# Two token blocks of a dense mixture read back and made into operands before the sparse mixture ends; rows kept in the sparse order, output scattered

**Profile.** How to read it: one execution, slowest core, us unless ns; L and a number is a source line. 1 busy time by engine, 2 the same in 40 slices (tenths; PEclk the granted TensorE clock), 3 DMA queues, 4 the chain that set the end, 5 groups by cost and what they waited for, 6 DMA issues and landing times.

```text
span 1237.5 us, 23533 instructions
## 1 busy us (share of the span) xinstructions
PE 1167.0 (94%) x8563; PEld 1120.7 (91%) x8564; DVE 696.4 (56%) x1125; ACT 539.5 (44%) x1110; POOL 600.9 (49%) x733
## 2 busy tenths in 40 slices
PE   8999579999999866899998999999999999999999
PEld 7888469999999766899997999999999999999998
DVE  8998644443344265555553556566556556556554
ACT  5677425454444343443443434434434434434431
POOL 5476213354322134377683686774653653653610
PEclk9999889999999967999998999999999999999999
DMA  7886422443342130211312131156110010010002
GB/s 244 285 259 231 162 61 87 151 163 118 123 163 90 34 127 1 84 33 60 100 47 81 35 101 62 43 185 212 64 52 26 27 52 26 27 52 26 27 1 77
DMA packets 64732, 117.58 MB, mean 95 GB/s; under 512 B 8368, under 2 KB 41648, under 8 KB 64640
## 3 DMA queue, kind: packets, MB, share of 16 engines
q1 hardware_dynamic: 55936, 92.94, 22.8%
q0 software_dynamic: 5248, 18.68, 4.6%
q10 hardware_dynamic: 3456, 4.72, 1.0%
HBM read 93.71 MB, written 22.61 MB: 94 GB/s over the span
## 4 chain that ended last, share of the span: by engine, by line
PE 82%; DVE 4%; ACT 3%; issue 3%; DMA 2%; POOL 1%; ACTq 0%; SPq 0%; POOLq 0%; DVEq 0%
PE bank L1111 20%; PE bank L1112 19%; PE bank L1113 19%; PE bank L1033 3%; PE bank L1045 3%; PE bank L1035 3%; PE bank L1047 3%; PE bank L1046 3%; PE bank L1034 3%; PE bank L1056 2%; DVE x_sums L1982 1%; PE bank L935 1%; PE bank L1020 1%; PE bank L1107 1%; DMA acc<-y_rows 0%
## 5 line engine op out<-in xcount | busy, mean ns | idle before, releaser
L1111 PE MATMUL bank<-x_hi,a_hi 128*128 128x256 f32 x960 | 276.8, 288 | 23.9 <-POOL x_lo L794 10.1
L1113 PE MATMUL bank<-x_hi,a_lo 128*128 128x256 f32 x960 | 274.5, 286 | 0.0
L1112 PE MATMUL bank<-x_lo,a_hi 128*128 128x256 f32 x960 | 274.4, 286 | 0.0
L1111 PE MATMUL bank<-quad_hi,act_hi 128*128 128x384 f32 x768 | 258.5, 337 | 0.0
L1112 PE MATMUL bank<-quad_lo,act_hi 128*128 128x384 f32 x768 | 257.9, 336 | 0.0
L1113 PE MATMUL bank<-quad_hi,act_lo 128*128 128x384 f32 x768 | 257.6, 335 | 0.0
L1111 PEld LDWEIGHTS bank<-x_hi,a_hi 128*128 128x128 f32 x960 | 186.0, 194 | 27.1 <-issue 18.7
L751 POOL TENSOR_TENSOR a_lo<-a_sums,a_hi 128x256 fp32r<-128x256 f32 x176 | 130.1, 756 | 139.8 <-ACT a_hi L1454 138.8
L2057 DVE SCALAR_TENSOR_TENSOR acc<-bank,pw,acc 128x384 f32<-128x384 f32 x168 | 103.5, 616 | 162.6 <-PE bank L1113 162.6
L1113 PEld LDWEIGHTS bank<-x_hi,a_lo 128*128 128x128 f32 x960 | 186.6, 194 | 0.0
L1112 PEld LDWEIGHTS bank<-x_lo,a_hi 128*128 128x128 f32 x960 | 186.5, 194 | 0.0
(11 more groups left out here) (251 smaller groups left out, 2100.3 us busy)
## 6 DMA issues: line engine op xcount, KB each, us to landing
inputs<-qka SPq DMA_DIRECT2D x24, 512.0 KB, 4.7
w1q<-w1b SPq DMA_DIRECT2D x16, 768.0 KB, 4.6
w_in<-w2b SPq DMA_DIRECT2D x16, 768.0 KB, 4.7
w_raw<-w1a SPq DMA_DIRECT2D x7, 1536.0 KB, 7.0
w_raw<-w2a SPq DMA_DIRECT2D x7, 1536.0 KB, 6.8
x_ops<-stage SPq DMA_DIRECT2D x30, 256.0 KB, 2.3
inputs<-gated SPq DMA_DIRECT2D x24, 256.5 KB, 3.2
vin<-v SPq DMA_DIRECT2D x24, 256.0 KB, 4.8
```

The source lines that it names most:

```text
L1111: pe.matmul(o, hi, x_hi, start=first, stop=False, skip_group_check=True)
L1112: pe.matmul(o, hi, x_lo, start=False, stop=False, skip_group_check=True)
L1113: return pe.matmul(o, lo, x_hi, start=False, stop=True, skip_group_check=True)
```

**Old kernel.**

- median of 3 runs: 1245.04 us (1240.99 to 1247.8)
- the profiled execution's own time: 1239.68 us
- its span: 1237.5 us, mean granted clock 0.974
- TensorE matmuls: 1167.0 us busy (94%), 8563 of them
- VectorE, ScalarE, GpSimd: 56%, 44%, 49% busy
- time the last sparse hidden tile is turned: 410.95 us, the one before 401.36 us (the chain)
- last scatter to `y_rows`: issued at 429.3 us; 27 scatters, 994 ns each on GpSimd
- load of block 0 from `y_rows`: 432.89 us, 6.00 us in the chain
- TensorE waiting for a ring row load: 6.1 us, once

**Computes.**

```python
x = attention(q, k, v, alpha)          # (4, 768 tokens, 8 heads x 48) -> x of 3072 x 384
# sparse mixture: every token goes through the one expert it is nearest to
expert_idx = argmax(normed(x) @ normed(emb).T / tau)        # 8 experts
for e in range(8):
    mask = expert_idx == e
    out[mask] = gate[mask, None] * (relu(x[mask] @ w1[e]) @ w2[e])     # 384 -> 1024 -> 384
# dense mixture: every token goes through all 4 experts
p = domain_probs / (domain_probs.sum(-1, keepdims=True) + 1e-09)
for e in range(4):
    out2 += p[:, e:e + 1] * (relu(x2 @ w1b[e]) @ w2b[e])               # x2 is out, 384 -> 1024 -> 384
```

**Change tried.** The rows of the sparse result are no longer put at their tokens' own places but in the order of the sparse tiles without gaps, so the first 768 rows are complete long before the stage ends. Each token's mixture shares and number go to `row_table` by 24 small scatters at the same places, and are read back as `row_share`.
In the sparse stage block 0 is loaded before tile 15 and block 1 before tile 21, by a DMA of ScalarE's queue. TensorE turns their rows between the steps of the tiles, ScalarE copies them out, and GpSimd makes the 15 operands of each, three a tile. Those of block 0 stay in SBUF; those of block 1 are stored in `x_ops` and loaded again after the first dense product. The sums, roundings and low parts of blocks 0 and 1 on VectorE and ScalarE in the dense stage go away. The scratch for these operands lies in the place of the second half expert's weights, whose load waits until they are made.
The output is scattered by GpSimd, one tile of 128 rows at a time, where SyncE stored two tiles with one plain DMA. The ring of rows for block 3 is turned in unit 9 instead of 8. The diff, cut:

```diff
+STAGE_AT = {3: 4, 4: 7, 5: 11, 6: 13, 7: 15, 8: 15, 9: 15, 10: 18, 11: 22, 12: 25, 13: 30}
+SHARE = E2 + 1
+FIRST_TURN, SECOND_TURN = 15, 21
...
-        x_ops = nc.dram_tensor("x_ops", (BLOCKS, 2, P, OPS * THIRD), F32).ap()
+        x_ops = nc.dram_tensor("x_ops", (GROUPS * BLOCKS - 1, 2, P, OPS * THIRD), F32).ap()
+        row_table = nc.dram_tensor("row_table", (TOKENS, SHARE), F32).ap()
...
         @block.sync
...
             last_tile = sp.value_load(last_i[0:1, 0:1], min_val=NT - 1, max_val=TILES - 1)
             sp.wait_ge(scattered, last_tile * 16 + 16)
-            for i in range(3):
-                sp.dma_start(acc[:, 2 * i:2 * i + 2, :], rows(2 * i, 2)).then_inc(rows_loaded[i], 16)
-            for i in range(2):
-                sp.dma_start(acc[:, SUBS + 3 * i:SUBS + 3 * i + 3, :], rows(SUBS + 3 * i, 3)).then_inc(rows_loaded[3 + i], 16)
             quad_second(0)
+            sp.wait_ge(first_made, BLOCKS * OPS)
+            sp.wait_ge(first_stored[0], 16 * (OPS + 1) // 2)
             quad_first(1)
-            sp.wait_ge(x_low_first, lows_before(2)[0])
-            sp.wait_ge(x_low_last, lows_before(2)[1])
             quad_second(1)
...
                 if q == 5:
-                    for i in range(SUBS, GT):
+                    for i in range(SUBS, SUBS + 3):
                         load_ring(i)
                 quad_second(q)
+                if q == 5:
+                    for i in range(SUBS + 3, GT):
+                        load_ring(i)
                 if q <= 7:
                     upto = STAGE_AT[2 * q - 1] - 1
...
-                if q == 8:
-                    for i in range(0, SUBS, 2):
-                        store(UNITS // 2 - 2, i, 2)
-                if q == 9:
-                    for i in range(0, SUBS, 2):
-                        store(UNITS // 2 - 1, i, 2)
-            for i in range(0, SUBS, 2):
-                store(UNITS - 2, i, 2)
-            for i in range(0, SUBS - 2, 2):
-                store(UNITS - 1, i, 2)
-            for i in range(SUBS - 2, SUBS):
-                store(UNITS - 1, i, 1)
-            for i in range(3):
-                sp.wait_ge(out_stored[i], 16 * SUBS // 2)
-            sp.wait_ge(out_stored[3], 16 * (SUBS // 2 + 1))
+            for i in range(GROUPS * BLOCKS):
+                sp.wait_ge(out_stored[i], 16 * SUBS)
...
         @block.gpsimd
...
+                x, i = k // OPS, STAGED[k % OPS]
+                m, at = k % OPS, ORDER.index(i)
+                a, b, c, d = ((w1_places if x < BLOCKS else stage_sum)[:, n, :] for n in range(4))
+                done, before = (first_made, k) if x < BLOCKS else (staged, k - BLOCKS * OPS)
+                if x == 0:
+                    high, low = x_hi[0][:, at, :], x_lo[0][:, at, :]
+                elif x == 1:
+                    pair = w1_places[:, 4:6, :] if m % 2 == 0 else spare_pair
+                    high, low = pair[:, 0, :].bitcast(F32R), pair[:, 1, :].bitcast(F32R)
+                else:
+                    high, low = stage[:, k % 2, 0, :], stage[:, k % 2, 1, :]
+
+                def make(o, in0, in1, how):
                     pool.wait_ge(stage_order, piece.now())
-                    pool.tensor_tensor(o, m, n, how).then_inc(stage_order, piece.one())
+                    pool.tensor_tensor(o, in0, in1, how).then_inc(stage_order, piece.one())
...
-                    pool.wait_ge(op_stored[k % 2], 16 * (k // 2))
+                if x == 1 and m >= 2:
+                    pool.wait_ge(first_stored[m % 2], 16 * (m // 2))
+                if x >= BLOCKS and before >= 2:
+                    pool.wait_ge(op_stored[k % 2], 16 * (before // 2))
                 pool.wait_ge(stage_order, piece.now())
-                pool.tensor_copy(stage[:, k % 2, 0, :], source).then_inc(stage_order, piece.one())
+                pool.tensor_copy(high, source).then_inc(stage_order, piece.one())
                 pool.wait_ge(stage_order, piece.now())
-                pool.tensor_tensor(stage[:, k % 2, 1, :], source, stage[:, k % 2, 0, :].bitcast(F32),
-                                   ALU.subtract).then_inc(staged, 1)
+                pool.tensor_tensor(low, source, high.bitcast(F32), ALU.subtract).then_inc(done, 1)
+                if x == 1:
+                    pool.wait_ge(first_made, k + 1)
+                    pool.dma_start(x_ops[0, :, :, at * THIRD:(at + 1) * THIRD].rearrange("h p t -> p h t"),
+                                   pair).then_inc(first_stored[m % 2], 16)
+
+            def place_shares(n):
+                pool.indirect_dma_start(out=row_table[:, :],
+                                        out_offset=bass.IndirectOffsetOnAxis(ap=token_place[:, n:n + 1], axis=0),
+                                        in_=token_share[:, n, :], in_offset=None).then_inc(shares_placed, 16)
+
+            for i in range(1, NT - 3):
+                gather(i + 3, (i + 3) % 2)
+                scatter(i)
+                if i == 1:
+                    pool.wait_ge(quad_w1_loaded, 16)
+                if i < 7:
+                    a_part(0, i - 1)
+                elif i < 15:
+                    for at in range(2 * (i - 7), min(2 * (i - 6), OPS)):
+                        if at == 0:
+                            pool.wait_ge(a_summed, A_SUMS)
+                        pool.tensor_copy(a_op(a_hi, at), a_full(ORDER[at])).then_inc(a_high, 1)
+                        a_rest(0, at)
+                if i <= NT // 2:
+                    place_shares(2 * i - 2)
+                    place_shares(2 * i - 1)
+                if FIRST_TURN < i <= FIRST_TURN + 5:
+                    for k in range(3 * (i - FIRST_TURN - 1), 3 * (i - FIRST_TURN)):
+                        stage_op(k)
...
+                if SECOND_TURN <= i < SECOND_TURN + 5:
+                    for k in range(OPS + 3 * (i - SECOND_TURN), OPS + 3 * (i - SECOND_TURN + 1)):
+                        stage_op(k)
...
-                pool.wait_ge(product_done, OPS * (UNITS // 2 - BLOCKS + x) + THREAD * (part + 1))
+                pool.wait_ge(product_done, 1 if x == 1 else OPS * (UNITS // 2 - GROUPS * BLOCKS + x) + THREAD * (part + 1))
                 span, cols = (slice(part * n, (part + 1) * n) for n in (THREAD, THREAD * THIRD))
-                for h, place in ((0, x_hi[x]), (1, x_lo[x])):
-                    pool.dma_start(place[:, span, :], x_ops[x, h, :, cols].bitcast(F32R).rearrange("p (n t) -> p n t", t=THIRD)
-                                   ).then_inc(ops_loaded[3 * x + part], 16)
-
-            x_rests(0, 0, POOL_LOWS[0])
+                for h, place in ((0, x_hi[x % BLOCKS]), (1, x_lo[x % BLOCKS])):
+                    pool.dma_start(place[:, span, :],
+                                   x_ops[x - 1, h, :, cols].bitcast(F32R).rearrange("p (n t) -> p n t", t=THIRD)
+                                   ).then_inc(ops_loaded[3 * (x - 1) + part], 16)
+
+            def a_rests(q, begin, end):
+                for at in range(begin, end):
+                    a_rest(q, at)
+
+            def give(v, begin, end):
+
+                _, g, _, _, b = unit_of(v)
+                for i in range(begin, end):
+                    n = b * SUBS + 2 * THIRDS[i // 2] + i % 2
+                    pool.wait_ge(dy_used, SUBS * v + i + 1)
+                    pool.indirect_dma_start(out=out[:, :],
+                                            out_offset=bass.IndirectOffsetOnAxis(ap=row_token[:, g * GT + n:g * GT + n + 1], axis=0),
+                                            in_=acc[:, n, :], in_offset=None).then_inc(out_stored[g * BLOCKS + b], 16)
+
+            for i in range(2):
+                pool.wait_ge(first_stored[i], 16 * ((OPS + 1 - i) // 2))
+            for part in range(3):
+                load_ops(1, part)
+            pool.wait_ge(tokens_known, 1)
             for u in range(UNITS):
                 q, _, _, _, b = unit_of(u)
+                if u in (UNITS // 2, UNITS // 2 + 1):
+                    give(u - 2, 0, SUBS)
...
-                        load_ops(1, part)
+                        load_ops(3, part)
                 elif q + 1 < SETS:
                     a_rests(q + 1, 0, OPS)
                 for k in range(STAGE_AT.get(u - 1, 0), STAGE_AT.get(u, 0)):
-                    stage_op(k)
+                    stage_op(BLOCKS * OPS + k)
+            give(UNITS - 2, 0, SUBS)
+            give(UNITS - 1, 0, SUBS)
...
         @block.tensor
...
+            def turn_tile(o, source, k_loaded, loads):
+
+                pe.wait_ge(k_loaded, loads * 16)
+                for k in range(KT):
+                    last = pe.transpose(o[:, k * P:(k + 1) * P], source[:, k * P:(k + 1) * P], ident[:, :])
+                last.then_inc(rows_turned, 1)
+
+            def turn_pair(n):
+
+                for tile in range(n, n + 2):
+                    if tile >= 2:
+                        pe.wait_ge(raw_copied, tile - 1)
+                    turn_tile(d_y[tile % 2], acc[:, tile, :], rows_loaded[tile // SUBS], 1)
+
```

(119 more changed lines are left out.)

233 lines of the change are left out of this document (56 added, 177 removed).

**Effect.** New time over old: 0.9951, so close to no change.

The changed kernel takes 1236.9 us (median of 11 runs, 1234.54 to 1239.13), the kernel before 1242.66 us beside it. The ratio is 0.9951, with a 95% interval of 0.9937 to 0.9965: faster by half a per cent, 5.8 us, where a gain of 38 us and 1207 us had been forecast. The profiled execution has a span of 1232.8 us.

A forecast was written before the change was run, and what follows sets the result against it. The prediction took a serial handover after the sparse stage as the limit there, TensorE elsewhere. Handover 43 us plus ring 4 less costs of 9 gave 38 us, from 1245 to 1207 us, range 1192 to 1222.

The forecast's parts named there:

- just fits: Sparse stage: GpSimd's copies and operations per block, about 30 us over five tiles of 9.6 us, fit with scatter and gather.
- mostly behind slack: Sparse stage: block 1 adds stores on GpSimd and may slip some microseconds, mostly hidden by slack.
- The turns inside the stage: Sparse stage: turning twelve tiles there was counted as a cost of 4 us.
- The handover: Sparse end to unit 3: block 0's operands made earlier bring unit 3's first copy from 538.2 to 495 us, 43 less.
- the waits that were allowed for: Units 1 and 2: block 1's store and reload, held-back w1 load and second-half weights, together 4 us (estimate).
- The ring of rows for block 3: Near 660 us: the ring reload costing 5 us is moved and may give 4 us.
- The tail: End of the kernel: the scattered output was counted as a cost of 1 us.
- The way to slower: Sparse stage: GpSimd at about 15 us a tile delays ten tiles, 54 us more, ending near 1260 us; slower, chance 0.03.

**Why the prediction was wrong.**

- **The main cause.** The change makes the operands of two blocks on GpSimd inside the sparse stage, and that stage, where TensorE had needed 9.6 us a tile without a pause, grew from 247.7 to 283.3 us (from ScalarE's first copy of a tile's result to its last), 35.5 us more. GpSimd became the slowest engine there: over the last tiles its scatters stand 13.1 us apart. TensorE waited 16.8 us in the stage for rows that GpSimd gathers (none before), and the last six tiles took 73.6 us instead of 55.3. With block 1's operations and stores left out the kernel took 1219.64 us instead of 1236.9, and these six tiles took 60.5 us: all but the first (11.4 us, rows of block 1 are turned in it) and the last (10.6) went back to 9.6 to 9.8 us. What stays over the 55.3 us is the turn (1.8 us) and the last tile (3.4 us). With only the operations left out and every DMA kept it took 1223.49. With only the stores left out it took 1232.71. So GpSimd's work for block 1 cost some 17 us, over half of the miss: about 13 of them in the last six tiles, the others mostly in the handover (unit 0, 15.2 us instead of 18.5).
- **The step that failed.** The forecast said that GpSimd's work "just fits" into the tiles and that what block 1 adds would be "mostly behind slack". The operations were sized right (30 us over five tiles; 6.4 us in the tile looked at). Not counted were the three store issues (2.25 us a tile) and 2.65 us of waits for its own results, flag loads and branches. With 6.35 us of operations and 2.05 for scatter and gather they make 13.3 us. The queue was some 3.5 us too long a tile, and its slack lasted for the first two of the last six tiles (11.4 and 9.6 us); the four behind them took 13.1, 16.0, 11.6 and 12.0.
- **What was not priced at all.** The 24 small scatters of the table put each gather 2.6 us later and cost 4.2 us in three tiles; replaced by one plain DMA, these tiles took 9.6 us again, but the plain DMA held up block 0's load and the kernel took 1242.02 us. GpSimd's operations lasted 1.3 to 1.6 us instead of 0.4 to 0.74 while VectorE subtracted two tensors in SBUF. The tile where this met block 0's operations, block 1's load and the next weights took 16.5 us: its gather came late, TensorE waited 4.3 us, and the granted clock was 0.72 on average over the 6 us that followed, the lower of its two levels for part of them. With the table scatters gone that tile still took 17.9 us, with the 20-byte pieces of the shares' read gone as well 17.1, so what is left as its cause is block 0's operations ahead of the gather together with the large loads; these two were not taken apart. The 18.8 us that it took in the kernel with plain output stores, whose sparse stage is the same, show how much it varies by itself.
- **The turns inside the stage: about right.** Forecast were 4 us for twelve tiles. Their 36 matmuls kept TensorE busy for 5.4 us, and it waited 2.4 us for block 0's load; the two tiles in which block 0 is turned took 5.0 us more than before.
- **The handover: right.** Unit 0 was to start at the sparse stage's end and unit 3 some 68 us later, 72 with the waits that were allowed for; from ScalarE's last copy of a sparse tile's result to unit 3's first copy it was 71.1 us, against 110.2 before. Unit 0 took 18.5 us (forecast 18), unit 1 24.1, unit 2 26.2, and TensorE's waits for block 1's reload came to 1.3 us. The gain was 39.1 us. It was given back upstream.
- **The ring of rows for block 3.** Its moved reload gave 7.6 us between unit 3 and unit 31, where 4 had been forecast: one unit took 33.8 us before and 26.2 with the change.
- **The tail: mis-sized.** The scattered output was put at 1 us; it cost 6.0 in the profiled executions and 4.1 by the medians. What follows the issue on GpSimd was not counted: 9.0 us from the last sum to the end instead of 3.0, and 3.0 again with plain stores, with which the kernel took 1232.79 us.
- **The way to slower** that was named, 15 us a tile on GpSimd over ten tiles, was the right mechanism: it was 13.1 us a tile over the last ones. It was held for unlikely, and between "fits" and this the forecast had no middle.
- **The sum.** The start -0.5, the sparse stage -35.5, the handover +39.1, the ring +7.6 and the tail -6.0 make 4.7 us by the two profiled executions (1237.5 to 1232.8), near the 5.8 us between the medians (1242.66 and 1236.9). With block 1's work, the table's traffic and the scattered output left out together the kernel took 1212.13 us, 5 us above the 1207 that had been forecast for the change with all of it.

**What to carry to other kernels.**

Before work is moved to an idle engine, write down that engine's whole loop for one tile: each operation, each DMA it issues, and the time between instructions, best from a stretch of the trace where it runs without waiting. If the sum exceeds the pacing engine's time a tile, the excess is paid in every tile once the slack is used up, here after two tiles. An engine that also issues the gathers and scatters of the critical stage is not idle in the useful sense, whatever its busy share (here 4 of 20 us before the change): its place in the queue is what the stage lives on.

**What was not expected of the hardware.**

- A GpSimd subtraction of 128x256 float32 took 0.74 us alone and 1.6 us beside VectorE's subtraction of two SBUF tensors (128x1024, 1.6 us each). The Trainium skill, "GPSIMD Engine Reference", section "8. Key points", says that GpSimd shares its SBUF interfaces with VectorE and contends with those VectorE instructions that have two SBUF inputs or run in a 2-port mode; the trace agrees. Beside VectorE's subtractions with one input in a TensorE output bank (`hid_lo<-bank,hid_hi`) the same GpSimd operation stayed at 0.72 to 0.75 us.
- A program whose last work is a scatter issued by GpSimd ended 8.1 us after the scatter's issue (1224.73 to 1232.8 us), where one that ends with a plain store needs 3.0 us in all from the start of the last sum. The median time to landing of these scatters is 2.6 us, the longest 7.7. From the last sum to the end it was 6.7 to 9.0 us in the five kernels that end with a scatter and 3.0 in the two with plain stores. What fills the time stays open.
- 60 KB read back in pieces of 20 bytes took 11.9 us to land beside other loads, in pieces of 480 bytes 5.4 us. Written in pieces of 20 bytes ahead of a load of 1152 KB in the same queue, it made TensorE wait 9.6 us for that load instead of 2.4.
